# Moving weight loads to ScalarE's DMA queue and spreading the first activation loads of a down phase

## The edit

Three things are changed. All weight chunks but the first four of the program are issued by ScalarE instead of SyncE, at slots of its own list. The first twelve G loads of a down phase, which were issued together at slot 182 of the up phase, are issued one per four slots from slot 178 on. At the start of the second MLP the rounding of chunk 1's sums (`high_S(2, 1)` and `low_S(2, 1)`) is done in slots 1 and 2 of the up phase, and no longer at the end of the down phase before.

```diff
+G_FIRST, G_EVERY = 178, 4
...
+        def load_raw(queue, phase, c):
+            n = CH * phase + c
+            if n >= 2:
+                queue.wait_ge(w_summed, 4 * (n - 1))
+                queue.wait_ge(w01_ready, n - 1)
+                queue.wait_ge(w2_ready, n - 1)
+            queue.dma_start(w_raw[:, n % 2].rearrange("p a b -> p (a b)"), w_laid[phase][c]).then_inc(
+                raw_loaded[n % 2], 16)
...
 # SyncE, up(m)
-                    c = own_chunk(s + 13, -7)
-                    if c is not None and c >= 4:
-                        load_raw(2 * m, c)
-                    if s in (160, 161):
-                        load_raw(2 * m + 1, s - 160)
-                    c = next_chunk(s, 2)
-                    if c is not None and c >= 2:
-                        load_raw(2 * m + 1, c)
-                    if s == 182:
-                        g_in_dram(m, 0)
-                        sp.wait_ge(o_ready, o_count_u(m, NB - 1, 4))
-                        for role in (C_, A_, D_):
-                            for u in range(UNITS_PER):
-                                load_g(m, 0, role, u)
+                    i, rest = divmod(s - G_FIRST, G_EVERY)
+                    if rest == 0 and 0 <= i < 3 * UNITS_PER:
+                        if i == 0:
+                            g_in_dram(m, 0)
+                            sp.wait_ge(o_ready, o_count_u(m, NB - 1, 4))
+                        load_g(m, 0, (C_, A_, D_)[i // UNITS_PER], i % UNITS_PER)
 # SyncE, down(m), last batch
                         if m == 0:
-                            load_raw(2, 0)
-                            load_raw(2, 1)
                             load_x2(0)
 # SyncE, between down(0) and up(1)
-            load_raw(2, 2)
-            load_raw(2, 3)
 # ScalarE, up(m), at the end of a slot
+                    if m == 1 and s == 1:
+                        high_S(2, 1)
+                    if m == 1 and s in (3, 4):
+                        load_raw(act, 2, s - 1)
+                    c = own_chunk(s, -5)
+                    if c is not None and c + 2 < CH:
+                        load_raw(act, 2 * m, c + 2)
+                    if s in (160, 161):
+                        load_raw(act, 2 * m + 1, s - 160)
+                    c = next_chunk(s, 16)
+                    if c is not None and c + 2 < CH:
+                        load_raw(act, 2 * m + 1, c + 2)
 # ScalarE, down(m), start
+                if m == 0:
+                    load_raw(act, 2, 0)
+                    load_raw(act, 2, 1)
 # ScalarE, down(m), last units
-                        if n - ND in (3, 5):
-                            high_S(2, (n - ND) // 5)
+                        if n - ND == 3:
+                            high_S(2, 0)
 # VectorE, up(m) and down(m)
+                    if m == 1 and s == 2:
+                        low_S(2, 1)
...
-                        if i in (4, 6):
-                            low_S(2, (i - 4) // 2)
+                        if i == 4:
+                            low_S(2, 0)
```

More of the change, by code:

```diff
@@ L334, in load_v @@
                 sp.dma_start(v_of(n), v_w[n]).then_inc(v_loaded[group_slot(n)], 16)
[L336 to L343, removed]
             def store_g(m, J, blk):
@@ L437, in _ @@
             load_v(1)
-            load_raw(0, 0)
+            load_raw(sp, 0, 0)
             for n in range(2, 9):
@@ L442, in _ @@
                 if n == 5:
-                    load_raw(0, 1)
+                    load_raw(sp, 0, 1)
             for n in range(9, GPS):
@@ L446, in _ @@
                 load_v(n)
-            load_raw(0, 2)
-            load_raw(0, 3)
+            load_raw(sp, 0, 2)
+            load_raw(sp, 0, 3)
             for n in range(GPS, GPS + 3):
```

## The program it belongs to

```python
x = np.ascontiguousarray(attn_out.transpose(0, 2, 1, 3)).reshape(B * S, H * D)
h = x @ w_in
g = h * np.clip(h + 3.0, 0.0, 6.0) / 6.0
x = g @ w_out                        # first MLP
h = x @ w_in2
g = np.maximum(0.01 * h, h)
out = g @ w_out2                     # second MLP
```

## The kernel as it stood

| what | before |
|---|---|
| median of 3 runs (lowest to highest) | 1138.83 us (1136.48 to 1140.78) |
| span of the profiled execution | 1135.2 us |
| TensorE matmuls busy | 1066.3 us, 94% |
| VectorE busy | 855.6 us, 75% |
| ScalarE busy | 539.9 us, 48% |
| GpSimd busy | 116.9 us, 10% |
| TensorE idle before L552 (up products) | 41.7 us |
| DMA moved | 163.20 MB, mean 144 GB/s |

### One profiled run, no edit

The page is one execution under the profiler, slowest core; times in us unless marked ns, Lnnn a source line. Parts: engine busy times, 40 slices in busy tenths (PEclk is TensorE's granted clock), DMA queues, the critical chain, the costliest instruction groups (busy, mean ns, idle before and its releaser), DMA issues.

```text
span 1135.2 us, 18731 instructions
## 1 busy us (share of the span) xinstructions
PE 1066.3 (94%) x7104; PEld 1035.5 (91%) x7104; DVE 855.6 (75%) x1307; ACT 539.9 (48%) x898; POOL 116.9 (10%) x134
## 2 busy tenths in 40 slices
PE   6779999999996899999999699999979899999998
PEld 5668989989996899999999699999969899999998
DVE  5789897697695995868678598575758985959593
ACT  2546665565574754444444354242435544444442
POOL 1122200000022500000002240000114200000000
PEclk9989999999998999999999999999989899999999
DMA  8426535535247425252523272424475443433401
GB/s 215 136 77 211 172 125 174 155 123 174 101 167 257 165 91 195 71 198 81 192 87 107 85 235 106 173 97 162 149 257 175 146 159 105 148 131 131 148 29 42
DMA packets 90633, 163.20 MB, mean 144 GB/s; under 512 B 8528, under 2 KB 74064, under 8 KB 90032
## 3 DMA queue, kind: packets, MB, share of 16 engines
q1 hardware_dynamic: 90544, 162.01, 43.1%
HBM read 99.06 MB, written 62.91 MB: 143 GB/s over the span
## 4 chain that ended last, share of the span: by engine, by line
PE 80%; DVE 9%; DMA 3%; issue 3%; ACT 2%; SPq 2%; POOL 1%; DVEq 0%; ACTq 0%; POOLq 0%
PE ps L613 41%; PE ps L552 32%; PE ps L489 3%; PE ps L512 3%; PE ps L501 2%; DMA w_raw<-in_w_down 2%; DVE o_lo L881 2%; SPq L351 1%; DVE s L918 1%; DVE g L925 1%; DMA first_qk<-in_qk_t 1%; DVE o_lo L887 1%; DVE w_lo L856 1%; DVE x L877 1%; DVE w_lo L851 1%
## 5 line engine op out<-in xcount | busy, mean ns | idle before, releaser
L552 PE MATMUL ps<-o_hi,w_hi 128*128 128x384 f32 x896 | 314.0, 350 | 41.7 <-ACT s L719 21.3
L552 PE MATMUL ps<-o_hi,w_lo 128*128 128x384 f32 x896 | 304.8, 340 | 0.0
L552 PE MATMUL ps<-o_lo,w_hi 128*128 128x384 f32 x896 | 304.3, 340 | 0.0
L613 PE MATMUL ps<-o_hi,w_hi 128*128 128x384 f32 x896 | 300.4, 335 | 0.0
L613 PE MATMUL ps<-o_lo,w_hi 128*128 128x384 f32 x896 | 300.4, 335 | 0.0
L613 PE MATMUL ps<-o_hi,w_lo 128*128 128x384 f32 x896 | 300.2, 335 | 0.0
L887 DVE TENSOR_TENSOR o_lo<-G,o_hi 128x768 fp32r<-128x768 f32 x224 | 214.7, 970 | 107.7 <-ACT o_hi L697 107.5
L697 ACT CAST o_hi<-G 128x768 fp32r<-128x768 f32 x224 | 187.4, 838 | 219.7 <-PE ps L613 198.4
L552 PEld LDWEIGHTS ps<-o_hi,w_hi 128*128 128x128 f32 x896 | 171.6, 192 | 51.2 <-ACT s L719 20.4
L552 PEld LDWEIGHTS ps<-o_lo,w_hi 128*128 128x128 f32 x896 | 172.1, 192 | 0.0
L552 PEld LDWEIGHTS ps<-o_hi,w_lo 128*128 128x128 f32 x896 | 171.7, 192 | 0.0
(11 more groups left out here) (61 smaller groups left out, 1032.0 us busy)
## 6 DMA issues: line engine op xcount, KB each, us to landing
g_dram<-g SPq DMA_DIRECT2D x256, 192.0 KB, 1.9
G<-g_dram SPq DMA_DIRECT2D x128, 384.0 KB, 4.9
qk<-in_qk_t SPq DMA_DIRECT2D x42, 330.0 KB
w_raw<-in_w_up SPq DMA_DIRECT2D x16, 512.0 KB, 4.3
w_raw<-in_w_down SPq DMA_DIRECT2D x16, 512.0 KB, 3.8
v_win<-in_v_w SPq DMA_DIRECT2D x42, 192.0 KB, 4.2
x<-d SPq DMA_DIRECT2D x16, 384.0 KB, 2.5
x<-x SPq DMA_DIRECT2D x4, 1536.0 KB, 7.7
```

Of the source, the lines that this page charges most:

```text
L552: last = nc.tensor.matmul(ps[:, u_bank(J, op), 0:TH], wt, ot, start=(n == 0 and op in (1, 2, 5)), stop=(n == 5), skip_group_check=True)
L613: last = nc.tensor.matmul(ps[:, banks.start + e, 0:TH], wt, ot, start=(fresh and c == 0 and i == 0), stop=(c == CH - 1 and i == 2), skip_g ...
```

## A guess before measuring

The prediction took the kernel as bound by TensorE, nearly always busy, so only its idle time counted. 1138.8 - 20 (up phases) - 4 (second MLP's start) = 1114.8 us, with 1 us allowed for issuing: 1116 us, range 1108 to 1127.

## Timing with the edit

Change in run time: -2.6%.

The changed kernel took 1108.01 us, median of four runs (1104.99 to 1111.19), beside 1138.49 us of the kernel before on the same chip: ratio 0.9738, 95% interval 0.9716 to 0.976, so 30.5 us less (27 to 32). The profiled execution spans 1109.4 us after 1135.2, which is 25.8 us less: it was the slowest of the four (1111.19 us), while the 1135.2 us of before lie near the lowest of that kernel's runs.

The account below looks back on a forecast made before the run.

Parts of the forecast that it names:

- 10 us per phase: Both up phases: 9.2 us wait and up to 3 us clock, limited by busy VectorE; 10 us each, 20 us total.
- up to 3 us: Behind the pause in each up phase: clock averaging 0.93 over 44 us loses about 3 us to half speed, recoverable.
- the chunk has a queue of its own and the G loads go out one per four products, so I expect the pause to vanish: Each up phase: both changes together remove TensorE's 9.17 us wait for a snapshot behind the late weight chunk.
- 4 us: Second MLP's start: later rounding removes the first wait, ScalarE issues chunk 2 about 4 us earlier; gain 4 us.
- 1 us for ScalarE's issuing: Allowance on the whole time for ScalarE issuing the weight chunks: 1 us added, 1114.8 to 1116 us.
- The way to end slower: Both up phases: late chunks block ScalarE's snapshots some 3 us each, taking back 36 us, ending near 1151 us; slower 0.04.

## Review

### Why the prediction was right, and where its reasons were not

**The cause.** The kernel became 30.5 us faster (1138.5 to 1108.0, ratio 0.9738) mainly because twelve loads of the down phase's activations, 384 KB each, no longer go out in one burst. With the loads spread alone, and nothing else changed, the kernel took 1115.0 us after 1138.6: 23.6 us of the gain. The burst had kept TensorE waiting over 9 us in the last batch of each up phase; with the spread that batch takes 70.1 us instead of 82.3 in the first up phase, and 69.6 instead of 81.1 in the second. Both sides of the burst are in that wait: the weight chunk behind it went out some 7.7 us later in the batch than with the spread, and then took 9.6 us to land. The later rounding at the start of the second MLP is the rest: with the rounding put back alone, the kernel took 1113.3 us after 1108.0, with overlapping intervals, and that stretch 19.7 us after 14.3.

**Forecast and size.** The prediction was 1116 us, range 1108 to 1127, and faster with 0.91. The direction and the places were right; the time came out 8 us lower and inside the range by 0.01 us, so that it is inside is luck. Of the 8 us, 3 lie in the traces (25.8 us less, where 22.8 were forecast), and most of the rest is the difference between the medians (30.5 us less) and the two profiled executions, which no stretch explains.

**"10 us per phase".** The prediction counted 9.2 us of pause and up to 3 us of half clock, and took 2 us off because VectorE, busy 40.3 of 44 us behind the pause, would not let TensorE close up. Mis-sized: the phases lost 11.9 and 11.5 us, nearly the full 12.2, and nothing had to be taken off for VectorE. Its limit was already in the time before, as a wait of 3.3 us for its sum, and that wait is 3.3 us after the change too. The likely reason, argued and not tested, is that the pause left VectorE no backlog, since it too had stood still in it (0.00 us busy in 9.2).

**The clock.** The two pauses of the kernel before, in its windows view (columns: stretch, length, busy us of PE, PEld, DVE, ACT and POOL, granted clock, DMA share, GB/s):

```profile
346.60:355.78 9.18, 0.01 (x1) 0.00 (x0) 0.00 (x0) 1.05 (x3) 1.00 (x2) 0.73 0.99 359
843.50:852.85 9.35, 0.08 (x1) 0.00 (x0) 0.00 (x0) 1.05 (x3) 1.00 (x2) 0.62 0.98 359
```

The granted clock averaged 0.73 and 0.62 in them, and 0.92 and 0.93 in the 44 us behind them. Right behind the pauses the matmuls started 0.32 us apart instead of 0.17, for 5.3 us in the first phase and 3.2 us in the second: TensorE had stood still, and ran at the lower of its two levels when it began again. At 0.17 us these matmuls would have taken 2.5 and 1.5 us less. After, with no such pause, the whole batch is granted 0.98, and TensorE is busy 2.6 and 1.6 us less in the two batches. So the clock gave back less than the "up to 3 us" per phase that the prediction counted.

**"the chunk has a queue of its own and the G loads go out one per four products, so I expect the pause to vanish".** This step named two reasons and only one was needed. With the own queue alone the kernel took 1130.6 us. The chunks then landed in 4.2 and 6.5 us in spite of the burst, but a store of the activations g, issued behind the burst, landed 10.3 us after its issue, and ScalarE stood 10.8 us for a free buffer: the pause moved from one transfer to another behind the same burst. With everything but the own queue the kernel took 1110.9 us (on another chip, where the kernel before took 1136.6), which the runs can't tell from 1108.0, and the profiled executions span 1109.5 and 1109.4 us. The Trainium skill, "DMA: Bandwidth & Descriptors", section "Issuing engines are not separate DMA queues", says that transfers issued by different engines run on the same DMA engines and that issuing from several saves only issue time. Beside the spread the runs agree: the own queue shortened the three stretches that hold the gain by nothing that stands out. Beside the burst it saved more than issue time: the chunks landed in 4.2 and 6.5 us on their own queue, and in 9.6 us behind the burst on SyncE's, in the kernel before.

**The start of the second MLP, "4 us".** The term was right: 18.99 us became 14.34. The mechanism was half right. The prediction let ScalarE, by issuing the chunk itself, bring it forward. With the later rounding alone, and SyncE issuing, the stretch took 14.33 us; with ScalarE issuing and the old rounding, chunk 2 went out 9.35 us after the first product, as late as before. The early rounding had held ScalarE for 5.2 us, and with it the last operand and VectorE's last sum. Behind that sum stand both the output store before chunk 2 in SyncE's list and VectorE's last reading of the buffer that chunk 2 fills, so freeing ScalarE freed either queue. ScalarE's queue is even the later one: chunk 2 goes out 5.4 us after the first product from ScalarE, which first stands 3.3 us for GpSimd's sum, and 3.9 us after it from SyncE.

**"1 us for ScalarE's issuing".** It does not show: beside the kernel with the same spread and rounding where SyncE issues, the three stretches are 0.2 and 0.5 us longer and 0.6 us shorter. (ScalarE's busy time, 540.1 us after 539.9, says nothing of it, since issues are not counted in it; one issue on ScalarE's queue takes 0.33 to 0.41 us.)

**The way to end slower.** It had ScalarE wait some 3 us for each late chunk. The direction exists: down chunks land in 5.1 us, median, after 3.8. But ScalarE's longest wait for one in the last batch of the first up phase is 0.75 us, and TensorE's only wait for a snapshot there is 1.2 us, where one of 1.0 us stood before. The chunks land just about when they are needed, and the 3 us each did not come.

### What to carry to other kernels

When a short transfer is late behind a long burst, look at what else stands behind the burst before giving the one transfer another queue: the next one in line becomes the wait. Spread the burst over the time that is there, at a rate beside which the steady loads and stores still land in their slack, and check that slack in the trace after; here only one rate was run, one load per four products. When a wait ends on one engine, follow what that engine would have done next: here one early rounding held an operand, a sum, a store and then the next load.

### What the runs showed that was not expected

A later, quite different wait took the place of the first almost whole: 11.7 us of ScalarE standing for a weight chunk in the kernel before became, with the own queue alone, 10.8 us of standing for a store, with the chunk in time; 3 to 5 us had been expected. And stretches that no edit touched differ between kernels: in the four kernels whose list is the same up to there, the last batch of the first up phase began between 318.2 and 320.8 us, a scatter of the size of the smaller effects here, so the parts were read between marks inside one trace.
